# Attention beside a first network: scores, values and transposes in one place behind the even first product, for ten pairs

### What is the reference?

```python
def _attn_ref(q, k, v):
    block, window = (32, 16)
    k_sum = k.reshape(B, H, nb, block, D).max(axis=3)
    v_sum = v.reshape(B, H, nb, block, D).mean(axis=3)
    scores_l = scale * q @ k^T, kept where |i - j| < window
    scores_s = scale * q @ k_sum^T + log(block)
    a = softmax(concatenate([scores_l_m, scores_s]))
    return np.matmul(a, concatenate([v, v_sum]))

def _moe_ref(x, w_in, w_out):
    h = x @ w_in
    g = h * np.cos(h)
    return (g @ w_out)
# then the same with g = h * tanh(softplus(h))
```

### What does the change do?

For n = 6, 8, 10, 12, 14, 22, 24, 26, 28, 30 (JOINT) the scores of pair j+1, the values of pair j-1 and the transposes of pair j stand together behind first product n, and the odd step before has no small products. The values of these pairs (JOINT_O) go to bank 5, where odd steps have h. They wait for the g of step n-1, and first product n+1 waits for their x_lo. In steps 15 and 31 (CLOSING) the values of pair j stand behind the first product, in banks 6 and 7 as before. ScalarE's copies and VectorE's masking and x_lo are moved to match.

```diff
@@ -60,6 +60,9 @@
     LAST = 2 * STEPS - 1
     AHEAD = 3
     BORDER = C + LAG1
+    JOINT = [n for n in range(6, MIX, 2) if n not in (C, C + LAG1, C + 2 * LAG1)]
+    JOINT_O = [FIRST + n // 2 - 1 for n in JOINT]
+    CLOSING = [C - 1, MIX - 1]
     EARLY_CHUNKS = 4
     TURNS = 5
     HALF = REACH + S // 2
@@ -205,6 +208,8 @@
         def o_bank(j):
             if j <= FIRST:
                 return ps[:, O_BANKS[j], 0:NB * QB].rearrange("r (u c) -> r u c", u=2)
+            if j in JOINT_O:
+                return ps[:, 5, 0:NB * QB].rearrange("r (u c) -> r u c", u=2)
             return ps[:, 6:8, 0:2 * QB]
 
         def vsum_bank(b):
@@ -613,7 +618,7 @@
                 if j > 0:
                     pe.wait_ge(masked, NB * j)
                 if j >= FIRST + 3:
-                    pe.wait_ge(x_lo_done, j - 1)
+                    pe.wait_ge(x_lo_done, j - 2 if j - 2 in JOINT_O else j - 1)
                 for u in range(2):
                     for h in range(2):
                         for e in range(2):
@@ -634,8 +639,6 @@
 
                     pe.wait_ge(masked, NB * (j + 1))
                     pe.wait_ge(pt_sb, j)
-                if j == PAIRS - 1:
-                    pe.wait_ge(x_lo_done, j)
                 for h in range(2):
                     for u in range(2):
                         last = nc.tensor.transpose(pt_bank(j)[:, h, u * P:(u + 1) * P], probs_tile(j)[:, 2 * h + u, :], ident[:])
@@ -648,7 +651,9 @@
                     pe.wait_ge(vsum_spread, j // 2 + 1)
                 else:
                     pe.wait_ge(vw_in[j % 2], 32 * ((j - FIRST) // 2 + 1))
-                if j > FIRST:
+                if j in JOINT_O:
+                    pe.wait_ge(g_ready, 2 * (j + 1 - FIRST))
+                elif j > FIRST:
                     pe.wait_ge(masked, NB * min(j + 2, PAIRS))
                 if j <= FIRST and O_BANKS[j] in O_BANKS[:j]:
                     pe.wait_ge(x_lo_done, max(i for i in range(j) if O_BANKS[i] == O_BANKS[j]) + 1)
@@ -669,6 +674,8 @@
                     pe.wait_ge(x2_lo_done, 4 * (t + 1))
                 if MIX <= n < MIX + 2 or 2 <= n < MIX:
                     pe.wait_ge(g_ready, n - 1)
+                if n - 1 in JOINT:
+                    pe.wait_ge(x_lo_done, FIRST + n // 2)
                 if n == MIX + 3:
                     pe.wait_ge(pt_sb, PAIRS)
                 if n >= MIX + 4:
@@ -785,11 +792,21 @@
 
             def ahead_of_first(n):
                 j = FIRST + n // 2
-                if 0 < n < MIX and n % 2 == 0:
+                if 0 < n < MIX and n % 2 == 0 and n not in JOINT:
                     if j + 1 < PAIRS:
                         scores(j + 1)
                     transpose_probs(j)
-                if 1 < n < MIX and n % 2 == 1:
+                if 1 < n < MIX and n % 2 == 1 and j not in JOINT_O and n not in CLOSING:
+                    weigh_values(j)
+
+            def behind_first(n):
+                j = FIRST + n // 2
+                if n in JOINT:
+                    if j + 1 < PAIRS:
+                        scores(j + 1)
+                    weigh_values(j - 1)
+                    transpose_probs(j)
+                if n in CLOSING:
                     weigh_values(j)
 
             for n in range(STEPS + LAG1):
@@ -797,6 +814,7 @@
                 ahead_of_first(n)
                 if n >= 2 and not opens_tile(behind - 1):
                     first_product(n)
+                behind_first(n)
                 if opens_tile(behind):
                     first_product(n + 1)
                 if behind >= 0:
@@ -830,7 +848,7 @@
                     act.wait_ge(o_mm, j - TURNS + 1)
                 if j >= FIRST:
                     act.wait_ge(o_mm, j)
-                if FIRST < j < PAIRS - 1:
+                if FIRST < j < PAIRS - 1 and 2 * (j - FIRST) not in JOINT:
                     act.wait_ge(masked, NB * (j + 2))
                 nc.scalar.copy(probs_t_tile(j)[0:KC, :].rearrange("k (h c) -> k h c", h=2), pt_bank(j)).then_inc(pt_sb, 1)
 
@@ -904,14 +922,20 @@
                 if n == 0:
                     nc.scalar.preload_act_table(ACT.Sin)
                 if 1 < n < MIX and n % 2 == 1:
-                    x_hi_part(j)
+                    if j not in JOINT_O and n not in CLOSING:
+                        x_hi_part(j)
                     if j + 1 < PAIRS and n != BORDER + 1:
                         nc.scalar.preload_act_table(ACT.Exp)
                         exponentials(j + 1)
-                if 0 < n < MIX and n % 2 == 0:
+                if 0 < n < MIX and n % 2 == 0 and n not in JOINT:
                     copy_probs_t(j)
                 if n >= 1:
                     g_hi_part(n - 1)
+                if n in JOINT:
+                    x_hi_part(j - 1)
+                    copy_probs_t(j)
+                if n in CLOSING:
+                    x_hi_part(j)
                 if n == 1:
                     copy_vsum(1)
                     x_hi_part(j)
@@ -986,6 +1010,8 @@
                     dve.wait_ge(pt_mm, j - 2)
                 if j >= FIRST:
                     dve.wait_ge(pt_mm, j - 1 if j < FIRST + 2 else j)
+                if 2 * (j - 1 - FIRST) in JOINT:
+                    dve.wait_ge(pt_sb, j)
                 block0 = PAIR[j][4]
                 for h in heads:
                     for u in range(2):
@@ -1035,6 +1061,10 @@
                     normalise(FIRST + n // 2 + 1)
                 link(nc.vector.scalar_tensor_tensor(out=r[:], in0=turns[:], scalar=-PI2_LO, in1=r[:],
                                                     op0=ALU.mult, op1=ALU.add))
+                if n in JOINT:
+                    x_lo_part(FIRST + n // 2 - 1)
+                if n in CLOSING:
+                    x_lo_part(FIRST + n // 2)
                 nc.vector.tensor_scalar(r[:], r[:], QUARTER, QUARTER - TURN, ALU.min, ALU.max).then_inc(r_ready, 1)
 
             nc.vector.memset(warm[:], 0.5).then_inc(warm_set, 1)
@@ -1070,15 +1100,17 @@
 
             for n in range(STEPS):
                 j = FIRST + n // 2
-                if 0 < n < MIX and n % 2 == 0 and j + 1 < PAIRS:
+                if 0 < n < MIX and n % 2 == 0 and j + 1 < PAIRS and n not in JOINT:
                     mask_scores(j + 1)
                 if n == BORDER + 1:
                     normalise(j + 1)
                 if n >= 1 and not tile_ends(n - 1, LAG1):
                     g_cos(n - 1)
-                if 1 < n < MIX and n % 2 == 1:
+                if 1 < n < MIX and n % 2 == 1 and j not in JOINT_O and n not in CLOSING:
                     x_lo_part(j)
                 reduce_argument(n)
+                if n in JOINT and j + 1 < PAIRS:
+                    mask_scores(j + 1)
                 if n == 0:
                     normalise(FIRST + 1)
                 if n % 2 == 0 and 2 <= n < 2 + 2 * NP:
```

### Where does the old version spend its time?

One profiled execution on the slowest core, in us unless ns is written; L12 is line 12 of the kernel. 1 busy time (PEld: TensorE's weight loads), 2 busy tenths in 40 slices (PEclk: granted clock), 3 DMA queues, 4 the chain that ended last, 5 costly groups with the idle time before them and its releaser, 6 DMA issues.

```text
span 598.8 us, 9017 instructions
## 1 busy us (share of the span) xinstructions
PE 589.1 (98%) x3312; PEld 471.8 (79%) x3312; DVE 474.7 (79%) x844; ACT 318.5 (53%) x628; POOL 259.3 (43%) x236
## 2 busy tenths in 40 slices
PE   7899999999999999999999999999999999999997
PEld 6677777777777778888887878888888888888885
DVE  6988888888866766778888799999976677767675
ACT  5955666556666562434333755545644444644452
POOL 5778877762322212367676335443222212212210
PEclk9999999999999999999999999999999999999999
DMA  8999413111121000223222100000100000100001
GB/s 272 315 332 315 122 47 102 52 50 39 39 55 40 18 1 18 54 88 107 75 101 88 36 0 1 1 1 1 71 0 1 0 2 1 70 1 1 1 1 70
DMA packets 29179, 38.72 MB, mean 65 GB/s; under 512 B 10832, under 2 KB 15696, under 8 KB 29136
## 3 DMA queue, kind: packets, MB, share of 16 engines
q1 hardware_dynamic: 29136, 38.15, 21.0%
HBM read 34.21 MB, written 3.15 MB: 62 GB/s over the span
## 4 chain that ended last, share of the span: by engine, by line
PE 88%; DVE 6%; DMA 1%; ACT 1%; issue 1%; SPq 1%; POOL 1%; DVEq 0%
PE ps L722 41%; PE ps L682 14%; PE ps L684 14%; PE ps L683 14%; PE ps L659 2%; PE ps L641 2%; DVE probs L1006 2%; DMA v_rows<-v_dram 1%; PE ps L621 1%; DVE arg L1030 1%; DVE turns L1027 1%; DVE arg L1036 1%; DVE probs L995 1%; DVE arg L1038 1%; SPq L316 0%
## 5 line engine op out<-in xcount | busy, mean ns | idle before, releaser
L682 PE MATMUL ps<-x_hi,win_hi 128*128 128x512 f32 x384 | 153.4, 399 | 0.0
L684 PE MATMUL ps<-x_hi,win_lo 128*128 128x512 f32 x384 | 150.4, 392 | 0.0
L683 PE MATMUL ps<-x_lo,win_hi 128*128 128x512 f32 x384 | 150.1, 391 | 0.0
L509 POOL TENSOR_TENSOR g_lo<-g_raw,g_hi 128x512 fp32r<-128x512 f32 x45 | 64.4, 1430 | 171.9 <-ACT g_hi L868 168.6
L505 POOL TENSOR_TENSOR g_lo<-arg,g_hi 128x512 fp32r<-128x512 f32 x48 | 69.6, 1450 | 93.5 <-ACT g_hi L865 93.5
L927 ACT ACTIVATE arg<-arg,bias_halfpi 128x512 f32<-128x512 f32 x48 | 34.8, 725 | 124.7 <-DVE arg L1038 124.7
L684 PEld LDWEIGHTS ps<-x_hi,win_lo 128*128 128x128 f32 x384 | 72.1, 188 | 16.2
L682 PEld LDWEIGHTS ps<-x_hi,win_hi 128*128 128x128 f32 x384 | 72.1, 188 | 16.0 <-issue 0.2
L683 PEld LDWEIGHTS ps<-x_lo,win_hi 128*128 128x128 f32 x384 | 72.2, 188 | 15.0
L722 PE MATMUL ps<-g_hi,wout_hi 128*128 128x512 f32 x192 | 75.7, 394 | 0.0
L722 PE MATMUL ps<-g_hi,wout_lo 128*128 128x512 f32 x192 | 75.4, 393 | 0.0
(11 more groups left out here) (98 smaller groups left out, 981.6 us busy)
## 6 DMA issues: line engine op xcount, KB each, us to landing
win_raw<-w_in_dram SPq DMA_DIRECT2D x32, 256.0 KB, 2.8
wout_raw<-w_out_dram SPq DMA_DIRECT2D x32, 256.0 KB, 3.5
v_rows<-v_dram SPq DMA_DIRECT2D x4, 768.0 KB, 8.6
keys_ring<-kw_dram SPq DMA_DIRECT2D x16, 192.0 KB, 3.2
v_ring<-vw_dram SPq DMA_DIRECT2D x16, 192.0 KB
out_dram<-result SPq DMA_DIRECT2D x12, 256.0 KB, 2.2
k_t<-k_dram SPq DMA_DIRECT2D x7, 400.0 KB, 9.4
q_ring<-q_dram SPq DMA_DIRECT2D x16, 128.0 KB, 3.5
```

The lines of the kernel that those rows point to most:

```text
L509: nc.gpsimd.tensor_tensor(g2_lo[n % 3][:], g_raw[n % 2][:], g2_hi[n % 3][:].bitcast(F32), ALU.subtract).then_inc(g_lo_done, 1)
L682: nc.tensor.matmul(dst, win_hi[c][:, k, :], x_hi[t][k][:], start=(k == 0), stop=False)
L683: nc.tensor.matmul(dst, win_hi[c][:, k, :], x_lo[t][k][:], start=False, stop=False)
L684: last = nc.tensor.matmul(dst, win_lo[c][:, k, :], x_hi[t][k][:], start=False, stop=(k == KD - 1))
```

### How fast was the old version?

| | |
|---|---|
| time, median of 3 runs | 601.1 us (600.76 to 602.39) |
| the profiled execution: its own time, its span | 600.83 us, 598.8 us |
| granted TensorE clock over the span | 0.999 of full speed |
| busy of the span: TensorE, VectorE, ScalarE, GpSimd | 98%, 79%, 53%, 43% |
| the chain that ended last, share on TensorE | 88% |
| 118 to 131 us (steps 14, 15): TensorE, VectorE, GpSimd busy | 12.62, 11.03, 8.61 us |
| 169 to 182 us (steps 22, 23): TensorE, VectorE, GpSimd busy | 13.00, 8.91, 3.42 us |
| VectorE, start of the reduction (L1027) to the end of g (L1022), step 23 | 179.93 to 184.77 + 0.68: 5.5 us |
| the pair's small products in step 22, 24, 26 start at | 169.57, 182.59, 195.59 us |

### What did the forecast say?

The prediction took TensorE's stream as the bound in the first network's overlap stage. It summed -2.0 (joined places) + 2.5 (waits for g) + 1.2 (step 16) = +1.7 us on 601.1, giving 602.8 us, range 599.6 to 605.4.

### What happened to the run time?

The kernel needs nearly the same time, 0.28% more.

The changed kernel took 603.42 us (median of 21 runs, 601.81 to 605.17); the kernel before, in the same sessions, 602.27 us (median of 21, 600.42 to 602.95). The ratio is 1.0028, 95% interval 1.0018 to 1.0039: slower, by about 1.1 to 2.3 us (the medians differ by 1.15 us, the ratio stands for 1.7 us). The profiled execution has a span of 601.6 us against 598.8 us.

The account below looks back on a forecast made before the run.

Parts of the forecast that it names:

- TensorE's stream bounds the stage: First network's overlap stage, about 6.5 us a step: TensorE almost never idle, so saved switches and new waits reach the end in full.
- The saving of a joined place: Attention's small products on TensorE: about 0.2 us for entering and leaving a place; ten joined places give 2 us back.
- TensorE reaches the values about 6.0 us after the reduction began: Early joins: TensorE gets there after a second product, a first product and the scores, against 6.7 us until g is formed.
- Five early waits for g of 0.5 us each: Early joined places: values writing bank 5 wait for the previous odd step's g, costing 2.5 us in all.
- a later start would hide VectorE's wait for ScalarE's exponentials: Early odd steps: part of the 6.7 us to g is this wait, so only 0.5 us per join was taken.
- its rival: VectorE's early steps run like late ones once shifted against GpSimd; waits vanish except part of step 16's: 599.5 us, no separate chance.
- The wait of step 16's scores for x_lo: After step 15's values move behind the first product: 1.5 us more, less 0.4 of a hidden wait, 1.2 us net.
- The five late joins wait for nothing: Late in the stage g takes 5.5 us by the table, so these joins cost no wait.

### Why was the prediction right in direction, and where its terms missed?

**The main cause.** The change saves switching on TensorE, by putting scores, values and transposes into one joined place, but makes the values of a pair wait until g = h cos(h) of the step before is formed, because they now go to the PSUM bank that holds that step's h. VectorE's chain to g contained the normalisation of the next pair's probabilities. From the start of the reduction TensorE leaves about 6.0 us, and in the early part of the stage the chain was longer twice: 7.34 us in step 5, with a wait for ScalarE's exponentials and a slowing beside GpSimd, and 7.28 us in step 13, with a slowing beside GpSimd. TensorE waited 1.42 us at step 6 and 1.35 us at step 14. With the normalisation moved behind the argument reduction and nothing else altered, both waits vanished and the kernel took 599.73 us, ratio to the kernel before 0.9965 (0.9950 to 0.9979), against 1.0028 (1.0018 to 1.0039) for the change as made.

**TensorE's stream bounds the stage, so savings and waits reach the end in full: right.** Counted from first product 4, all waits and savings by step 32 add up to +0.88 us in the profile, and +0.87 us still stands at the last first product of the second network.

**The saving of a joined place, forecast 0.2 us, ten times: right.** A pair without waits went from 13.00 to 12.84 us, and all savings together came to about 1.9 us (five times 0.15 in the early half, 1.1 in the late), against 2.0. With only the five late joins and step 31 the first network's last tile began 0.86 us earlier; the kernel took 601.37 us, ratio 0.9990 (0.9975 to 1.0004), which the time alone does not tell from no change.

**TensorE reaches the values about 6.0 us after the reduction began: right.** In step 9 of the changed kernel it was 6.02 us.

**Five early waits for g of 0.5 us each: the sum was near by luck, the reasoning was not.** The forecast was 2.5 us, the waits were 2.77 us, but in two places of 1.4 us and none at steps 8, 10 and 12. It took one chain length, 6.7 us of step 11, for all. In the changed kernel step 9 took 5.88 us, step 13 took 7.28 and step 5 took 7.34. The forecast also said that a later start would hide VectorE's wait for ScalarE's exponentials. That held in steps 9 and 13, and failed in step 5, where the wait was 1.22 us. In the kernel before it was 0.66 us in step 5 and 0.58 us in step 11. The first product of step 5 now starts 0.71 us sooner after that of step 4, because the values ahead of it are gone, while ScalarE's exponentials end only 0.25 us sooner. Step 5 was also slowed beside GpSimd's g_lo, where one operation took 1.78 us; which of the two matters more at step 6 no run separates. In step 13 the third and fourth operation of the reduction took 1.09 and 1.40 us instead of 0.68 and 0.43, beside GpSimd's split of an output weight chunk. That this is their cause is shown: with that split held back until g was formed they took 0.68 and 0.43 us, and the values of step 14 waited for nothing. The Trainium skill, page SBUF — State Buffer, section Who interferes with whom, says that VectorE and GpSimd share one pair of ports, which only one of them holds at a time. By the same section of the Trainium skill a VectorE instruction contends for it with GpSimd when it has two SBUF inputs and GpSimd's instruction reads SBUF, or when it is in a two-port mode. The trace agrees: the slow operations read only SBUF, while those that read h in PSUM took 0.68 or 0.69 us in every step shown. The forecast named GpSimd only in its rival, where being shifted against it would shorten every early step; no term of its sum used where GpSimd's work stands in a given step, and that is what it missed.

**The wait of step 16's scores for x_lo, forecast 1.2 us net: the place was right, the size was not.** The scores of step 16 did wait for the x_lo of step 15, 0.60 us, less 0.38 us that the transposes waited before: 0.22 us net. Step 18's transposes lost a wait of 0.23 us too, which the forecast did not count. The estimate used the normalisation of the kernel before, 1.77 us beside GpSimd; after the change it took 0.66 us there. With GpSimd's split held back in step 13 it took 1.59 us and the wait rose to 1.52 us. So this term depends on where GpSimd's work happens to fall, and the old trace's duration did not settle it.

**The five late joins wait for nothing: right** in the changed kernel. With the late joins alone one wait of 0.17 us appeared at step 22.

**The sum.** The forecast was +1.7 us and 602.8 us. Measured were 603.42 us and a ratio of 1.0028, which is also about +1.7 us (interval about 1.1 to 2.3 us); the forecast held a slowing of over 0.3% a little likelier (0.42) than one within 0.3% (0.38). That the two sums agree so closely is partly luck. In the two profiles, from first product 4 on, the terms are -1.9 us of savings, +2.77 us of waits for g, +0.22 us at step 16 and -0.23 us at step 18, together +0.87 us. The term that was too large was step 16's. The +0.87 us lies below the measured interval, and the other 1.9 us by which the two spans differ lie ahead of first product 4, where the kernels are the same. So some of the measured slowing is not explained by the waits, and stays open.

### What carries over to other kernels?

When small work is moved so that it reuses a buffer sooner, list every operation on the chain that frees the buffer, and compare its length at each step, not once, with the time that the bound engine leaves: here 5.88 us fitted into 6.02 and 7.28 did not. Work that nobody needs yet, such as the normalisation, belongs behind the chain, in the time of another engine's operation; moved there it turned +0.28% into -0.35%. A step that opens a new order runs without the slack of that order, so look at the first one by itself.

### What did the runs show of the hardware that was not expected?

Taking away one overlap of VectorE and GpSimd can only move it: with the split held back in step 13, 1.35 us of wait left step 14 and 0.92 us of it came back at step 16. The same instruction of VectorE took 0.66 us or 1.59 us in the same step (the multiplication of the normalisation in step 15), and 0.43 us or 1.40 us in step 13 (the last operation of the reduction), depending on what GpSimd did beside it.

Counted from a point shortly ahead of the first changed instruction, profiles of these kernels agree to a few hundredths of a microsecond as long as their instructions are the same: until step 20 the kernel with late joins alone stays within 0.01 us of the kernel before from step 4 on, while the starts of first product 4 range from 52.54 to 54.93 us over the six profiles. Differences of 0.1%, which the times alone did not settle, could be read that way; what lies ahead of that point is left out of such a reading.
